# Clustered attention in half steps: the row-maximum pass one half ahead, the first pair prepared through separate PSUM banks, constant operand rows by memsets

**Profile.** One profiled execution on the slowest core, in us unless ns is written; L12 is line 12 of the kernel. 1 busy time (PEld: TensorE's weight loads), 2 busy tenths in 40 slices (PEclk: granted clock), 3 DMA queues, 4 the chain that ended last, 5 costly groups with the idle time before them and its releaser, 6 DMA issues. The chain is left out here.

```text
span 840.2 us, 9537 instructions
## 1 busy us (share of the span) xinstructions
PE 642.5 (76%) x3077; PEld 429.6 (51%) x3077; DVE 573.4 (68%) x775; ACT 396.8 (47%) x818; POOL 450.8 (54%) x346
## 2 busy tenths in 40 slices
PE   3569989999899888487777778676877777668555
PEld 1326445555454443476666667565666666543111
DVE  2546666766767645688889998988989888842002
ACT  4105546455464346555655565656556555421002
POOL 2106667666575400687787877777877776400000
PEclk9999999999999999799999999999999999799887
DMA  8857354353341000250001000000100000078994
GB/s 198 207 132 196 86 129 106 83 147 79 86 112 40 1 1 0 76 225 26 25 1 50 2 26 25 26 26 0 51 0 1 1 1 1 0 301 313 389 387 162
DMA packets 64370, 78.11 MB, mean 93 GB/s; under 512 B 30688, under 2 KB 41024, under 8 KB 64320
## 3 DMA queue, kind: packets, MB, share of 16 engines
q1 hardware_dynamic: 64320, 77.50, 30.7%
HBM read 51.48 MB, written 3.15 MB: 65 GB/s over the span
## 5 line engine op out<-in xcount | busy, mean ns | idle before, releaser
L593 ACT ACTIVATE pr<-bank 128x384 f32<-128x384 f32 x192 | 89.3, 489 | 137.8 <-PE bank L498 136.2
L707 DVE TENSOR_REDUCE pmax<-bank 128x1 f32<-128x384 f32 x192 | 104.2, 555 | 67.4 <-PE bank L475 66.9
L967 PE MATMUL bank<-wh,gl 128*128 128x512 f32 x192 | 84.8, 442 | 73.0 <-DVE gl L919 73.0
L386 POOL TENSOR_TENSOR psm<-pr,psm 128x768 f32<-128x768 f32 x52 | 98.2, 1889 | 44.1 <-ACT pr L593 43.1
L956 PE MATMUL bank<-xh,wl 128*128 128x384 f32 x256 | 90.1, 352 | 30.0 <-POOL xl L869 16.0
L847 ACT ACTIVATE gh<-gn 128x384 fp32r<-128x384 f32 x64 | 33.5, 523 | 164.0 <-DVE gn L912 164.0
L869 POOL TENSOR_TENSOR xl<-x,xh 128x384 fp32r<-128x384 f32 x64 | 86.0, 1355 | 41.4 <-ACT xh L819 41.4
L498 PE MATMUL bank<-ops 128*128 128x384 f32 x384 | 104.6, 371 | 0.2 <-DMA ops<-mrow 0.2
L876 POOL TENSOR_SCALAR hu<-ha,absb 128x384 f32<-128x384 f32 x64 | 54.6, 853 | 87.3 <-ACT ha L826 87.3
L475 PE MATMUL bank<-ops 128*128 128x384 f32 x192 | 78.2, 417 | 23.9 <-DVE pmax L707 13.8
L498 PEld LDWEIGHTS bank<-ops 128*128 128x128 f32 x384 | 65.1, 193 | 54.6 <-issue 44.4
(11 more groups left out here) (159 smaller groups left out, 1116.2 us busy)
## 6 DMA issues: line engine op xcount, KB each, us to landing
web<-in_moe_w_dram SPq DMA_DIRECT2D x40, 512.0 KB, 11.3
wea<-in_moe_w_dram SPq DMA_DIRECT2D x24, 512.0 KB, 8.7
ops<-hi SPq DMA_DIRECT2D x48, 192.0 KB, 3.3
wraw<-in_moe_w_in_dram SPq DMA_DIRECT2D x16, 256.0 KB, 2.8
wraw<-in_moe_w_out_dram SPq DMA_DIRECT2D x16, 256.0 KB, 3.0
kqn<-in_k_dram SPq DMA_DIRECT2D x16, 192.0 KB, 3.2
kqn<-in_q_dram SPq DMA_DIRECT2D x16, 192.0 KB, 3.7
ops<-hi SPq DMA_DIRECT2D x32, 96.0 KB, 2.5
```

The costliest lines, as they stand in the source:

```text
L386: eng.tensor_tensor(psm[:, g % 2, :, :], pr[:, n % PR, :, :], prev, ALU.add).then_inc(psum_added, 1)
L593: act.activation(pr[:, n % PR, head, :], sbank[e % SR][:, 0:HALF], ACT.Exp, scale=SCALE).then_inc(exp_done, 1)
L707: dve.tensor_reduce(pmax[:, idx // 2, idx % 2:idx % 2 + 1], mbank[n % 2][:, 0:HALF], AX.X, ALU.max).then_inc(mx_taken, 1)
L967: last = pe.matmul(x2bank[G % 2][tt][:, :], g_[:, n % GR, tt * P:(tt + 1) * P], w_[:, F % WR, 1, :], start=(j == 0 and g_ is gl), stop=(j ...
```

**Old kernel.**

| | before |
|---|---|
| time, median of 3 runs | 838.6 us (837.12 to 839.7) |
| span of the profiled execution | 840.2 us |
| PE busy | 642.5 us, 76% |
| PE weight loads busy | 429.6 us, 51% |
| VectorE (DVE) busy | 573.4 us, 68% |
| GpSimd (POOL) busy | 450.8 us, 54% |
| ScalarE (ACT) busy | 396.8 us, 47% |

**Reference program.**

```python
q_assign = argmax(einsum('bhsd,hcd->bhsc', q_n, c_n))      # q_n, k_n, c_n: normalised
k_assign = argmax(einsum('bhsd,hcd->bhsc', k_n, c_n))
mask = q_assign[:, :, :, None] == k_assign[:, :, None, :]
scores = where(mask, scale * matmul(q, k.T), -1e9)
scores = scores - max(scores, axis=-1)
attn = exp(scores)
attn = attn / (sum(attn, axis=-1) + 1e-9)
x = matmul(attn, v)
# then x = rational_ffn(x), out = soft_moe(x)
```

**Modification.** The loop goes over 16 half pairs (g) instead of 8 pairs. In half step g the maximum pass of half g+1 runs beside the main pass of half g: 12 maximum matmuls in units 0 to 3, and their join, transpose (now into the bank of the row sums), copy and DMA in unit 4. The preparation of a pair is cut in two: transposes, splitting and cluster products in odd half steps, argmax and one-hot rows in the even ones after. The first pair is prepared ahead of the loop, through seven PSUM banks, with VectorE making its high parts and one of its low parts. The constant rows are written by memsets of VectorE (slot 0) and GpSimd (slots 1 and 2). k and q have load semaphores of their own. The core of the diff:

```diff
-    NMAX = 2 * T * 2
+    NHALF = 2 * NP
+    NMAX = 2 * TH * 2
...
-        def steps():
-            for s in range(-2, NP):
-                yield s, (s if s >= 0 else None), (s + 1 if 0 <= s + 1 < NP else None), (s + 2 if s + 2 < NP else None)
+        def half_steps():
+            for g in range(-1, NHALF):
+                yield (g, g >= 0, g + 1 if g + 1 < NHALF else None,
+                       (g + 3) // 2 if g % 2 and (g + 3) // 2 < NP else None,
+                       (g + 2) // 2 if g % 2 == 0 and (g + 2) // 2 < NP else None)
...
+                def spread_oh(r):
+                    sp.wait_ge(ohT_taken, 2 * (r + 1))
+                    sig = dist_oh[r % OPR]
+                    spread(Q1, 64, 80, ohT[0:16, :], r, 0, sig)
+                    spread(Q1, 0, 16, ohT[16:32, :], r, 1, sig)
+                    spread(K1, 64, 80, ohT[32:48, :], r, 0, sig)
+                    spread(K1, 0, 16, ohT[48:64, :], r, 1, sig)
+                def place_m(gm):
+                    m, h = divmod(gm, 2)
+                    sp.wait_ge(mT_taken, gm + 1)
+                    for head, row in ((0, 96), (1, 32)):
+                        sp.dma_start(ops[row:row + 1, m % OPR, head, Q2, h * HALF:(h + 1) * HALF].bitcast(F32),
+                                     mrow[head * TH:(head + 1) * TH, :].bitcast(F32)).then_inc(dist_m[m % OPR], 16)
...
+                load_kq(0)
                 load_kq(1)
...
+                spread_k(0)
+                spread_q(0)
+                sp.wait_ge(fill_dve, 2)
+                spread_oh(0)
+                load_v(0)
...
+                for g, _s, gm, rb, ra in half_steps():
+                    if rb is not None:
+                        spread_k(rb)
+                    if ra is not None:
+                        if ra == 1:
+                            sp.wait_ge(fill_pool, 2)
+                        spread_oh(ra)
+                    if gm is not None:
+                        if gm == 0:
+                            sp.wait_ge(fill_dve, 6)
+                        if gm == 2:
+                            sp.wait_ge(fill_pool, 6)
+                        place_m(gm)
+                    if rb is not None:
+                        spread_q(rb)
+                        if rb + 1 < NP:
+                            sp.wait_ge(raw_ready, 4 * (rb + 1))
+                            load_kq(rb + 1)
...
+            def adds_on_dve(g, kt):
+                return g + 1 >= NHALF or (g + 3 >= NHALF and kt >= 4)
...
+                lo_part(0, 0)
+                pool.wait_ge(lo_ready, 1)
+                for head, row in ROWS1:
+                    pool.memset(ops[row:row + 32, 1:OPR, head, Q1, :].bitcast(F32), 0.0)
+                    pool.memset(ops[row:row + 32, 1:OPR, head, K1, :].bitcast(F32), 0.0).then_inc(fill_pool, 1)
+                for head, row in ROWS2:
+                    pool.memset(ops[row:row + 32, 1:OPR, head, Q2, :].bitcast(F32), 0.0)
+                    pool.memset(ops[row:row + 32, 1:OPR, head, K2, :].bitcast(F32), 0.0).then_inc(fill_pool, 1)
+                pool.wait_ge(fill_pool, 4)
+                for head, row in ROWS2:
+                    pool.memset(ops[row:row + 1, 1:OPR, head, K2, :].bitcast(F32), 1.0).then_inc(fill_pool, 1)
+                pool.wait_ge(fill_pool, 6)
+                for g, s_, gm, rb, ra in half_steps():
+                    for kt in range(T):
+                        if s_ and not adds_on_dve(g, kt):
+                            add_p(pool, T * g + kt)
+                        if rb is not None and kt in (2, 4):
+                            lo_part(rb, kt // 2 - 1)
...
+            def prep_bank(r, item):
+                if r >= 1:
+                    return misc
+                return (sbank[0], sbank[1], sbank[2], mbank[0], obank, mbank[1], misc, sbank[0], sbank[1])[item]
...
-                def max_tile(m, idx):
-                    n = NMAX * m + idx
-                    if idx == 0:
+                def max_tile(gm, idx):
+                    n = NMAX * gm + idx
+                    m, half = divmod(gm, 2)
+                    if idx == 0 and half == 0:
                         pe.wait_ge(dist_hl[m % OPR], 256 * (m // OPR + 1))
                         pe.wait_ge(dist_oh[m % OPR], 64 * (m // OPR + 1))
                     if n >= 2:
                         pe.wait_ge(mx_taken, n - 1)
-                    head, rest = divmod(idx, 2 * T)
-                    t, h = divmod(rest, 2)
+                    head, rest = divmod(idx, 2 * TH)
+                    tt, h = divmod(rest, 2)
+                    t = half * TH + tt
                     pe.matmul(mbank[n % 2][:, 0:HALF], ops[:, m % OPR, head, Q1, t * P:(t + 1) * P],
                               ops[:, m % OPR, head, K1, h * HALF:(h + 1) * HALF], start=True, stop=True).then_inc(mx_ready, 1)
-                def m_item(m, has_prep):
-                    pe.wait_ge(negm_ready, m + 1)
-                    if has_prep:
-                        pe.wait_ge(nat_taken, m + 2)
-                    else:
-                        pe.wait_ge(ohT_taken, 2 * NP)
-                    pe.transpose(misc[0:2 * T, 0:P], negm[:, :], ident[:, :]).then_inc(mT_ready, 1)
+                def m_item(gm):
+                    pe.wait_ge(negm_ready, gm + 1)
+                    if gm >= 2:
+                        pe.wait_ge(z_taken, gm - 1)
+                    pe.transpose(zbank[0:2 * TH, 0:P], negm[:, :], ident[:, :]).then_inc(mT_ready, 1)
...
-                    if u == 0 and head == 0:
-                        pe.wait_ge(dist_m[i % OPR], 32 * (i // OPR + 1))
+                    if kt == 0 and head == 0:
+                        pe.wait_ge(dist_m[i % OPR], 64 * (i // OPR) + 32 * (h + 1))
...
                 def zsum(g):
                     pe.wait_ge(psum_added, (T - 1) * (g + 1))
+                    pe.wait_ge(mT_taken, min(g + 2, NHALF))
...
+                for x_ in range(2):
+                    for h in range(2):
+                        raw_item(0, x_, h)
+                cluster_item(0, 0)
+                cluster_item(0, 1)
+                nat_item(0)
+                oh_item(0, 0)
+                oh_item(0, 1)
+                for g, s_, gm, rb, ra in half_steps():
+                    for kt in range(T):
+                        n = T * g + kt
                         for part in range(2):
-                            if i is not None:
+                            if s_:
                                 scores(n, part)
-                            if m is not None and u <= 7:
-                                max_tile(m, 3 * u + part)
-                            if m is not None and u == 8 and part == 1:
-                                m_item(m, r is not None)
-                        if r is not None:
-                            if u < 4:
-                                raw_item(r, u // 2, u % 2)
-                            elif u < 6:
-                                cluster_item(r, u - 4)
-                            elif u == 6:
-                                nat_item(r)
-                            elif u == 9:
-                                oh_item(r, 1)
-                        if m is not None and u <= 7:
-                            max_tile(m, 3 * u + 2)
-                        if i is not None:
+                            if gm is not None and kt < 4:
+                                max_tile(gm, 3 * kt + part)
+                        if gm is not None and kt == 4:
+                            m_item(gm)
+                        if rb is not None:
+                            if kt < 4:
+                                raw_item(rb, kt // 2, kt % 2)
+                            else:
+                                cluster_item(rb, kt - 4)
+                        if ra is not None and kt == 0:
+                            nat_item(ra)
+                        if ra is not None and kt in (2, 3):
+                            oh_item(ra, kt - 2)
+                        if gm is not None and kt < 4:
+                            max_tile(gm, 3 * kt + 2)
+                        if s_:
                             if n >= 1:
                                 pv(n - 1)
-                            if n >= T + 2 and (n - T - 2) % T == 0:
-                                zsum((n - T - 2) // T)
-                        if r is not None and u == 8:
-                            oh_item(r, 0)
+                            if g >= 1 and kt == 2:
+                                zsum(g - 1)
...
+                for g, s_, gm, rb, ra in half_steps():
+                    for kt in range(T):
+                        n = T * g + kt
+                        if s_:
                             exps(n, 0)
                             exps(n, 1)
-                            if n >= T + 1 and (n - T - 1) % T == 0:
-                                evac_o((n - T - 1) // T)
-                            if n >= T + 3 and (n - T - 3) % T == 0:
```

(228 more changed lines are left out.)

18 lines of the change are left out of this document (6 added, 12 removed).

**Forecast.** The prediction took PE to bound full flow, working 25.35 of 28 us. Its terms, -18.5 for the start, +6.5 for moved work and +16.5 for added waits, summed to +4.5 us, so 843 us, range 827 to 858.

**After the run.** Change in run time: +3.6%.

The changed kernel takes 868.0 us (median of 4 runs, 866.9 to 869.7) against 839.2 us for the kernel before beside it: ratio 1.036, interval 1.033 to 1.038. It is 29 us slower.

A forecast was written before the change was run, and what follows sets the result against it.

The forecast's parts named there:

- The gain at the start: Pipeline fill before the main pass: twelve maximum matmuls instead of 24 and no argmax, flow from about 43.5, gaining 18.5 us.
- The wait behind the normalisation: Unit 4 of each half step: PE stands at the transpose behind VectorE's normalisation, 2 to 3 us per half step.
- The added loss of 2.2 us per pair net: Full flow: added waits, including less time for the maxima's DMA, cost 2.2 us per pair, 16.5 us over 7.5 pairs.
- 6.5 us of work moved into full flow: Full flow: twelve maximum matmuls and part of one preparation move there, an estimated 6.5 us of PE.
- The DMA of the maxima: Between transpose and next half's scores: shorter time for this DMA, counted within the added 2.2 us per pair.
- The other side: Behind the join: PE catches up in lighter units, losing only 0.7 us per pair, giving 832 us; chance of faster 0.35.

**Why the prediction missed: right in its direction, its added loss per pair too small.**

The kernel was forecast at 843 us, slower than before, with 827 to 858 as the range; it took 868 us.

The main cause of the outcome: in unit 4 of each half step VectorE has the normalisation ahead of the 0.16 us join of the maxima. PE, which sets the pace, stands 2.04 and 3.21 us for it, and behind each wait its granted clock falls from 1.00 to the lower level, 0.50, with 1.7 us of full clock lost in nine of ten falls and 3.4 us in one. A pair takes 40.9 us instead of 34.9. With the join moved ahead of the normalisation alone, the same kernel took 822.4 us instead of 868.0, and its clock in full flow went from 0.91 to 1.00.

Point by point:

- **The gain at the start** was forecast as a main pass that flows from about 43.5 us instead of 62.2, put at 18.5 us (the difference is 18.7). It was right in size. The first scores came at 40.1 instead of 57.6 us, 17.4 us earlier, and the gap of 3.63 us behind them, before, is gone; a wait of 3.71 us for the DMA of the maxima, at 59.3 us, stands in its place. Of the 17.4 us, 4.9 come from the preparation of the first pair (first maximum matmul at 26.6 instead of 31.5 us), the other 12.5 from what lies between there and the first scores: 12 maximum matmuls instead of 24, and no argmax and one-hot part of the second preparation.
- **The wait behind the normalisation** was forecast as 2 to 3 us per half step; the trace has 2.04 and 3.21. It was seen in the order of VectorE's program against the rows of the kernel before.
- **The added loss of 2.2 us per pair net** is the step that failed, twice over. First, it was put lower than the forecast's own figures: two waits of 2 to 3 us less one of 1.32 us make 2.7 to 4.7 us per pair, and nothing was named that would lower it. PE's waits for the maxima between 80 and 300 us came to 26.3 + 3.5 = 29.8 us in 5.4 pairs of 40.9 us, 5.5 us per pair; before they were 11.2 + 6.2 = 17.4 us in 6.3 pairs of 34.9 us, 2.8 us per pair. So the waits alone gave +2.7 us. Second, the clock was not in the sum at all: two falls of 1.7 us each are a shortfall of 3.4 us per pair. Together that is 6.1 us, against 6.0 measured (40.9 less 34.9). Seven pairs at 6.0 make 42 us of the 43.6 us that the main pass grew. The split is rougher than the sum: with the clock held up a pair took 38.4 us, 2.5 us less and not 3.4, though that run also had somewhat longer waits.
- **The size of the clock's part** was measured by itself. With ten matmuls without use put in front of the wait and the order unchanged, the clock stayed at 1.00 from 80 to 300 us and the kernel took 847.4 us, 20.6 us less. That this lies only 4 us above the forecast of 843 us is in part luck: a pair still took 3.5 us more than before, not 2.2, and the term for moved work, 6.5 us, was probably too large. The Trainium skill, "TensorE: Matmul & The Clock Gate", Part 1 on the HAM clock gate, says that the array's clock is throttled by default and that activity releases it, and its table has two states, 1.2 and 2.4 GHz. The traces agree: the levels are 0.50 and 1.00, and matmuls alone held the upper one.
- **6.5 us of work moved into full flow** is not seen by itself. In the changed kernel the main pass grew by 43.6 us, and seven longer pairs make 42 of them, so 1.6 us is left for it. With the join first, a pair takes 34.3 us instead of 34.9, which over seven pairs adds 4.2 us to the 17.4 us of the start; of these 21.6 us the two traces keep 19.8 and the medians 15.3. So 2 to 6 us are left for the moved work and all else, and 6.5 us was probably too much.
- **The DMA of the maxima** was counted among the added losses. In the changed kernel PE waited for it once, 3.71 us near the start at 59.3 us, and never in full flow: the join comes so late there that the one-hot transfers, issued until 220.4 us, are out of the way of the maxima, issued at 222.2. In full flow it showed only with the join first, at 1.90 us once per pair.
- **The other side**, in which PE catches up behind the join and the kernel is faster than before, did not come: in the stretch behind the wait PE was busy without a pause, 5.00 of 5 us, at 0.66 of its clock.

That it isn't the half step that costs was shown on the kernel before as well. With its join moved behind the normalisation, once per pair, it took 869.3 us instead of 838.2. A wait of 3.3 to 3.4 us stood there in each pair, and each step was 2.6 us longer where the clock stayed up behind the wait and 3.7 to 4.9 us longer where it fell.

**What to carry to other kernels.**

Before two pieces of work are put into one slot of an engine's program, ask who stands behind each: a 0.16 us reduction that the pacing engine waits for goes ahead of the 2.3 to 3.5 us of normalisation that nobody waits for yet. Price a new wait of TensorE in the middle of dense work as the wait and the clock behind it; here the second part was 20.6 of the 45.6 us between the two orders (868.0 and 822.4). The cheap look at it is the granted clock in windows of a microsecond or a few around the wait.

**What the runs showed of the hardware.**

The clock fell behind waits of 2.04 and 3.21 us in the changed kernel, behind every one of them between 80 and 300 us. Behind waits of 1.8 to 1.9 us, once per pair, in the kernel with the join first, it stayed at 1.00 in the whole stretch from 80 to 300 us. But the length of the wait does not settle it. In the kernel before with its join late, waits of 3.33 to 3.36 us had no fall behind them once, one with a shortfall of 1.7 us three times, and one of 3.4 us twice, with the clock at 0.50 for more than 6 us. The changed kernel had nine falls of 1.7 us and one of 3.4, and the kernel before one fall, behind a single wait of 3.25 us that ended at 286.22.

VectorE's multiply with two SBUF inputs took 0.56 us alone and 2.04 us where it started while GpSimd's addition was running, and ended about 0.4 us after it (219.01 + 2.03 = 221.04, 219.41 + 2.04 = 221.45). The Trainium skill, "SBUF — State Buffer", in its part on who interferes with whom, says that a VectorE instruction with two SBUF inputs contends with a GpSimd instruction that reads SBUF, and that the second to be issued is blocked. The trace agrees: here it made every second normalisation 1.5 us longer, and the wait behind it was 3.21 instead of 2.04 us.

At the start of the attention, matmuls ran at the slow pace in the kernel before though the record says 1.00: two score matmuls took 1.01 us at 57.57, 0.62 us in full flow. Two maximum matmuls took 0.98 us at 31.51 in the kernel before, with the record at 1.00, and 0.98 us at 26.59 in the changed kernel, with the record at 0.50 from 26 to 40 us. The durations, not the record, show the level there.
